# ScalarE's order inside an attention unit, and loads of r and k without their padding rows

### What is the reference?

```python
for t in range(S):
    cur = einsum('bhd,bhe->bhde', u * k[t], v[t])
    y[t] = einsum('bhd,bhde->bhe', r[t], state + cur)
    state = w[t][..., None] * state + einsum('bhd,bhe->bhde', k[t], v[t])
x = y.transpose(0, 2, 1, 3).reshape(3072, 384)
logits = x @ phi                        # 32 slots
d, c = softmax(logits, 0), softmax(logits, 1)
slot_in = d.T @ x                       # per expert: relu(slot_in @ w1) @ w2
x = c @ slot_out
return ((x @ w_a) * (x @ w_b)) @ w_out
```

### Which lines change?

In ScalarE's loop the boundary products of unit n+2 (both exponentials, the gain and the two small bonus copies) now come ahead of the keys' copy of unit n+1; the logarithm of unit n+3 follows it, and then the copies of xT and of x, which swap their order. Before, the copy of x stood first and the logarithm last. The loads of r and k of the first four units still bring all 128 rows (each buffer's padding rows become zero there); later units load rows 0 to 47 and 64 to 111 in two transfers, and those who wait for them count both.

```diff
+        def rk_loaded(n):
+            return 16 + 32 * (n // RKB)
...
-                sp.dma_start(rk_in[:, n % RKB].rearrange("p i a t -> p (i a t)"), rk[n]).then_inc(load_rk[n % RKB], 16)
+                for rows in (slice(0, P),) if n < RKB else (slice(0, D), slice(DP, DP + D)):
+                    sp.dma_start(rk_in[rows, n % RKB].rearrange("p i a t -> p (i a t)"), rk[n][rows]).then_inc(load_rk[n % RKB], 16)
...
-                pool.wait_ge(load_rk[n % RKB], 16 * n_load(n, RKB))
+                pool.wait_ge(load_rk[n % RKB], rk_loaded(n))
...
             for n in range(NT + 2):
                 if n % B == 1 and n > 1:
                     logits_out(n // B - 1)
-                if 1 <= n <= NT:
-                    keep_x(n - 1)
-                if n + 1 < NT:
-                    keys_tokenwise(n + 1)
                 if n + 2 < NT:
                     boundary_products(n + 2)
                 elif n + 1 < NT:
                     bonus_tokenwise(n + 1)
+                if n + 1 < NT:
+                    keys_tokenwise(n + 1)
+                if n + 3 < NT:
+                    log_decay(n + 3)
                 if 1 <= n <= NT:
                     keep_xT(n - 1)
-                if n + 3 < NT:
-                    log_decay(n + 3)
+                    keep_x(n - 1)
```

More of the change, by code:

```diff
@@ L765, in decayed_queries @@
             def decayed_queries(n):
-                dve.wait_ge(load_rk[n % RKB], 16 * n_load(n, RKB))
+                dve.wait_ge(load_rk[n % RKB], rk_loaded(n))
                 if n >= 2:
```

### What does the profiler show before the change?

The page is one execution under the profiler, slowest core; times in us unless marked ns, Lnnn a source line. Parts: engine busy times, 40 slices in busy tenths (PEclk is TensorE's granted clock), DMA queues, the critical chain, the costliest instruction groups (busy, mean ns, idle before and its releaser), DMA issues.

```text
span 290.9 us, 12845 instructions
## 1 busy us (share of the span) xinstructions
PE 262.0 (90%) x5378; PEld 199.4 (69%) x5378; DVE 162.8 (56%) x349; ACT 131.0 (45%) x330; POOL 128.1 (44%) x144
## 2 busy tenths in 40 slices
PE   5798699999999999965889999859999999999995
PEld 4676587777787877864355555435555399999995
DVE  1345477787878877775742322369853393444510
ACT  4336366666767666742322221130000564555441
POOL 4755375676667665531496876046441000000000
PEclk9999999999999999999799999998999999999999
DMA  7925438899989989999807999910000012222222
GB/s 246 348 75 184 134 127 287 289 290 373 306 292 340 344 312 307 393 363 359 299 2 229 372 391 412 381 61 0 0 2 1 0 36 98 86 83 81 99 90 81
DMA packets 28489, 59.42 MB, mean 204 GB/s; under 512 B 2480, under 2 KB 21552, under 8 KB 28464
## 3 DMA queue, kind: packets, MB, share of 16 engines
q1 hardware_dynamic: 28464, 59.11, 57.6%
HBM read 54.38 MB, written 4.72 MB: 203 GB/s over the span
## 4 chain that ended last, share of the span: by engine, by line
PE 77%; DVE 8%; issue 6%; ACT 6%; DMA 1%; POOL 1%; SPq 0%; DVEq 0%; ACTq 0%; POOLq 0%
PE cum L973 20%; PE bank L973 20%; PE xp L973 13%; PE sc L973 11%; PE bank L1048 4%; PE bank L1083 2%; PE cum L1015 2%; ACT e_neg L569 2%; ACT cum L578 2%; PE bank L1171 2%; DVE rr L770 2%; DMA w_in<-in_w_dram 1%; PE xp L1171 1%; PE sc L1212 1%; POOL q L550 1%
## 5 line engine op out<-in xcount | busy, mean ns | idle before, releaser
L494 POOL TENSOR_TENSOR kk<-rk_in,e_neg 128x512 f32<-128x512 f32 x24 | 28.5, 1186 | 27.2 <-ACT e_neg L569 27.1
L500 POOL TENSOR_TENSOR rkT<-rk_in 128x512 f32<-128x512 f32 x24 | 30.7, 1278 | 18.7 <-DMA rk_in<-in_rk_dram 17.3
L770 DVE TENSOR_TENSOR rr<-rk_in,cum 128x512 f32<-128x512 f32 x24 | 16.5, 688 | 37.3 <-ACT cum L578 32.7
L973 PE MATMUL bank<-g_hi,c_hi 128*128 128x384 f32 x96 | 32.2, 335 | 0.8 <-DVE g_lo L933 0.8
L534 POOL TENSOR_TENSOR cc<-c_row 128x512 f32<-128x512 f32 x24 | 27.7, 1153 | 11.7 <-ACT c_row L648 5.4
L973 PE MATMUL bank<-g_lo,c_hi 128*128 128x384 f32 x96 | 32.1, 334 | 0.0
L973 PE MATMUL bank<-g_hi,c_lo 128*128 128x384 f32 x96 | 32.1, 334 | 0.0
L724 ACT ACTIVATE o_sb<-bank,row_scale 128x384 f32<-128x384 f32 x24 | 14.0, 583 | 27.5 <-PE bank L973 27.5
L550 POOL TENSOR_TENSOR q<-bT,aT 128x512 f32<-128x512 f32 x12 | 15.6, 1301 | 23.1 <-DVE qq L917 11.6
L949 DVE TENSOR_TENSOR c_lo<-ccT_a,c_hi 128x512 fp32r<-128x512 f32 x18 | 12.4, 691 | 20.5 <-ACT c_hi L712 20.4
L598 ACT ACTIVATE kk_tok<-bank 128x512 f32<-128x512 f32 x24 | 14.3, 597 | 20.0 <-PE bank L1048 20.0
(11 more groups left out here) (175 smaller groups left out, 602.2 us busy)
## 6 DMA issues: line engine op xcount, KB each, us to landing
rk_in<-in_rk_dram SPq DMA_DIRECT2D x24, 512.0 KB, 5.2
w_early<-in_moe_w_dram SPq DMA_DIRECT2D x12, 512.0 KB, 6.2
w_early<-in_moe_w_dram SPq DMA_DIRECT2D x8, 768.0 KB, 7.2
w_late<-in_moe_w_dram SPq DMA_DIRECT2D x4, 1536.0 KB, 9.7
w_early<-in_moe_w_dram SPq DMA_DIRECT2D x4, 1536.0 KB, 9.4
w_in<-in_w_dram SPq DMA_DIRECT2D x24, 192.0 KB, 4.0
v_in<-in_v_dram SPq DMA_DIRECT2D x24, 192.0 KB, 5.2
out_dram<-o_sb SPq DMA_DIRECT2D x24, 192.0 KB, 1.9
```

The lines of the kernel that those rows point to most:

```text
L494: g.tensor_tensor(by_chunk(kk[:, n % 2]), by_chunk(rk_in[:, n % RKB, 1]), dec, ALU.mult).then_inc(kk_done, 1)
L500: g.tensor_tensor(rkT[:, n % 2], rk_in[:, n % RKB, 0], rk_in[:, n % RKB, 1], ALU.mult).then_inc(rk_done, 1)
L770: ve.tensor_tensor(by_chunk(rr[:, n % 2]), by_chunk(rk_in[:, n % RKB, 0]), e_pos[:, :, :, 0:TC], ALU.mult).then_inc(rr_done, 1)
L973: return t_.matmul(o, lhsT, rhs, start=start, stop=stop, skip_group_check=True)
```

### What were the times without the change?

| what | value |
|---|---|
| time, median of 3 runs | 296.18 us (292.08 to 297.5) |
| the profiled execution | 292.57 us, its span 290.9 us |
| TensorE matmul busy | 262.0 us, 90% of the span |
| VectorE, ScalarE, GpSimd busy | 162.8, 131.0, 128.1 us |
| chain that ended last | TensorE 77%, VectorE 8%, issue 6%, ScalarE 6%, DMA 1% |
| DMA issues of r and k | 24 of 512.0 KB, median 5.2 us to landing |

### What was predicted before the run?

TensorE, busy 28.65 us of 30, was taken to bound the kernel. The terms -2.6 + 1 - 1 - 1 = -3.6 us led from 296.18 to 292.6; predicted 292.5 us, 288 to 296.5 in 8 cases of 10.

### Did it help?

The edit cost 2.6% of the run time.

The changed kernel takes 299.68 us (median of 6 runs, 298.65 to 305.29) against 293.25 us for the kernel before (6 runs). The ratio is 1.0262, with a 95% interval of 1.0208 to 1.0316: slower by 2.6%. That is 6.4 us by the medians and 7.7 us by the ratio. Some executions of a kernel take some per cent longer than the others, and each ratio here leaves them out, while each median has them in. The profiled execution of after took 305.29 us with a span of 303.6 us. Part of its excess is a granted clock of TensorE of 0.50 from 35 to 43 us, the lower of its two levels (1.2 GHz in place of 2.4); TensorE had been busy 2.34 us of the 5 us before. So the windows, the timeline and the pace of the units are read behind that stretch, where the clock was 1.00.

A forecast was written before the change was run, and what follows sets the result against it.

The forecast's parts named there:

- That smaller loads save about 1 us: Loads of r and k: 128 KB less in each of 20 units, DMA engines 95% busy from 70 to 100 us; -1 us.
- That GpSimd's products have slack, so a late load costs little: GpSimd's products have slack to their readers, so only 1 us was taken for the smaller loads.
- That the exponentials can start about 0.7 us earlier: ScalarE, unit at 83 us: e_neg starts near 83.5, not 84.24; rr some 0.7 us earlier, removing its 2.6 us wait.
- That the keys' copy still fits: ScalarE, unit at 83 us: keys' copy ends near 85.5, its reader starts at 85.71; it just fits.
- That the new order brings 2.6 us, less 1 us for the logits: ScalarE's order: wait for rr removed, -2.6 us; later xT copy may delay logits 0.2 us in one unit of four, +1 us.
- That the startup gains 1 us: Startup, where v's load queues behind r and k: -1 us.
- The named way to a slower kernel: e_neg no earlier, keys' copy near 86.2, 0.5 us late in some 20 units: 303 us; slower by over 2%: 0.05.
- The base: Time before the change from which the sum started: 296.18 us; three times before spread from 292.08 to 297.5.
- The chances: Whole kernel: faster by over 2% 0.22, within 2% 0.73, slower by over 2% 0.05.

### Why was the prediction wrong?

The changed kernel took 299.68 us for 293.25, a ratio of 1.0262. The main cause of the loss is the form of the new loads. Rows 0 to 47 and 64 to 111 go in two transfers that each write one half of the partitions, and such transfers occupy the DMA engines longer for each byte, in a stage where those engines were 95% busy already. With the new loads alone, and ScalarE's old order, the median was 298.81 us against 293.96 us (ratio 1.0215, interval 1.012 to 1.0311). With all 128 rows loaded in two transfers, the median was 311.7 us when one wrote partitions 0 to 63 and the other 64 to 127; when one wrote the even and the other the odd partitions, the ratio was 0.9983 (interval 0.9927 to 1.004). With the halves written from even and odd DRAM rows the median was 312.77 us against 293.27 us (ratio 1.0574); with even and odd partitions written from contiguous halves of DRAM it was 292.79 us (ratio 1.0028). So neither the second transfer nor the DRAM side costs anything that can be measured, and writing by halves of the partitions does.

What it costs is read from the stretch of 70 to 100 us. Before, the main DMA queue used 94.6% of 16 engines for 9.72 MB, that is 0.946 x 16 x 30 / 9.72 = 46.7 engine-us for a MB. After, it used 106.2% for 7.95 MB, 64.1 engine-us for a MB. The same sum gives 61.5 with all rows by halves, 46.6 with even and odd rows, and 56.6 with the new loads alone. The quarter of r and k that was saved is 128 of 1510 KB for a unit and its share of the weights (r and k 512, w 192, v 192, and five pieces in five units of 614 on average), 8%, and the rate fell from 325 to 266 GB/s, 18%.

The Trainium skill, "SBUF — State Buffer", section "Door 1: The DMA port swizzle", says that partitions 0 to 63 reach only 8 of the 16 ports on the memory's DMA side, 64 to 127 the other 8, and gives 196 GB/s for a 64-partition and 328 GB/s for a 128-partition transfer of 1 MiB. The experiments agree with the rule: 250 and 275 GB/s for the whole stream with all rows of r and k by halves, 327 and 324 GB/s with the partitions spread. An estimate from that page's two rates, taken over to these smaller transfers, is 393 KB / 196 = 2.0 us for the reduced r and k and 524 KB / 328 = 1.6 us for the full ones: a quarter fewer bytes, and longer. The ports themselves are not seen in these traces.

How it reaches the end: the engines need 1.415 MB / 266 GB/s = 5.3 us a unit after (1382 KB of the sum above), and 1.546 MB / 325 = 4.8 us before. The units of 70 to 130 us took 5.25 us each after (11 units from 70.74 to 128.53 us) and 4.83 us before (11 units from 71.19 to 124.36). GpSimd's product of r and k waited 29.8 us for its load, for 14.3 before; its fixed order passes this on to `z` and to `kk` (the keys times their decay), and TensorE waited for `kk`. From the start of `rr` (r times its decay) in the 8th unit to that in the 24th the profiled execution took 82.56 us for 77.18, a loss of 5.4 us at a clock of 1.00. This execution was 12.7 us longer than the profiled one of before; 4.6 us of that lie ahead of the 8th unit, where the clock was 0.50 from 35 to 43 us, and 2.7 us behind the 24th. With the new loads alone the one profile, of a run of 295.1 us, shows no loss in this stretch (77.19 us, at 294 GB/s), and only the times of its other runs show the loss. The slower stretch itself is seen in the profile of the whole change and in those with all rows by halves.

Point by point:

- **That smaller loads save about 1 us.** This is the step that failed. The prediction priced the loads by their bytes, and took the DMA share of 0.95 as a reason for a gain. It did not ask whether a 48-row transfer uses the engines as well as a 128-row one. In place of -1 us the loads cost 298.81 - 293.96 = 4.9 us by the medians, 6 us by the ratio, and the engine time for a MB rose from 46.7 to 64.1 engine-us in the whole change.
- **That GpSimd's products have slack, so a late load costs little.** True at the pace of before, where the longest wait for r and k was 2.3 us and cost TensorE little. It fell once the loads of a unit took longer than the unit, 5.3 us for 4.8: slack absorbs one delay, and not a supply slower than the demand.
- **That the exponentials can start about 0.7 us earlier.** Right: the start of `e_neg` came 0.97 us after the bonus transposition before, and 0.09 us after it now, and TensorE's wait for `rr`, 2.6 us before, is in no row after. Neither is it with the new order alone.
- **That the keys' copy still fits.** Right: it ended 0.72 us ahead of its reader in the slowed kernel, and 0.43 us with the new order alone, in the unit at 80 us; the prediction had about 0.2.
- **That the new order brings 2.6 us, less 1 us for the logits.** The direction held for the steady stage, and the size is close to the net: with the order alone the stretch from the 8th unit to the 24th took 76.02 us for 77.18, a gain of 1.16 us in one profile of each. No loss at the logits' operand was seen there. The whole kernel did not show it (ratio 1.0008, interval 0.9938 to 1.0078).
- **That the startup gains 1 us**, because v's load queues behind those of r and k. Not borne out. This term too rests on smaller loads, and the first four units still load all rows. The 8th unit's `rr` started at 47.18 us before, at 48.77 with the new loads alone, at 49.95 with the order alone and at 51.78 in the whole change. The kernels with the old order lay between 46.72 and 51.89 us, so these differences are within the scatter, but no gain is in them. Part of the scatter is the clock: from 35 to 50 us it was 1.00 on average before, 0.89 with the order alone and 0.69 in the profile of the whole change.
- **The named way to a slower kernel**, `e_neg` starting no earlier and the keys' copy coming late, did not happen. The kernel got slower by a way that the prediction did not name.
- **The base.** The sum started from 296.18 us, the median of three runs. Over six runs the kernel before has 293.25 us, so the forecast change of -3.6 us missed by more than the two times alone suggest: the measured change is +6.4 us.
- **The chances.** The prediction gave 0.05 to a loss of over 2%. Two parts that do not depend on each other were put into one sum, and the part of which no row had shown anything like it, a transfer of 48 rows, was given a sign without a rival.

What stays open: whether the new order makes the loads' loss larger by asking for them sooner. The two ratios, 1.0215 for the loads alone and 1.0262 for both, overlap in their intervals, but the one profile of the loads alone has a cost of 56.6 engine-us for a MB, for 64.1. Nor was it tried to load only the 96 rows with the partitions of each transfer spread over both halves, which would show whether leaving out the padding can gain anything.

### What carries over to other kernels?

Price a changed transfer by which partitions it writes, and not by its bytes alone: cutting padding rows out of a full-width load can turn it into two half-width ones that keep the engines longer, and there the padding was cheap. Where the DMA engines are nearly full, as at 0.95 here, look at the share and the rate together; a share that rises while GB/s falls says that the form of the transfers has got worse. When a change has two unrelated parts, forecast and time each by itself: here one part was worth about 1 us in its stage and the other cost 5 to 6.

### What did the runs show of the hardware?

A transfer of 64 rows of 4 KB in steps of two partitions ran as well in this stream as a transfer of all 128: 327 and 324 GB/s in the windows of 70 to 100 us, for 325 with single full transfers. The time of transfers that had not been touched rose as well: the weights' pieces of 512 KB, in the same queue and on the same engines, landed after 10.1 us in place of 6.2 in the whole change.

In the first units TensorE stands still where its work is ready. With the order alone it reached the third decay sums at 17.98 us and began them at 20.14; the kernel before reached them at 19.66 and began them at 20.16. The chain of waits with the order alone (start, duration, what):

```profile
17.98 2.16 issue
20.14 1.05 PE cum L977 x40
```

The same place in the kernel before:

```profile
19.66 0.50 issue
20.16 1.05 PE cum L973 x40
```

`rr`, whose input these sums overwrite, had ended by 17.85 us in the former, and the logarithm that they read by 17.29. A similar halt stands inside a group of 64 matmuls, after the 62nd: 1.87 us before and with the order alone, 2.42 us after. What TensorE waits for there is not named by the profile, and no run tested it. At the third decay sums getting ready 1.68 us earlier brought 0.02 us.
